# q and k transposed together, their parts placed by DMA, and x split by token half, in an attention and two-MLP kernel

### Which function is being tuned?

```python
def _attn_ref(q, k, v, tau):                     # q, k, v: 4 x 8 x 576 x 64
    scale = 1.0 / np.sqrt(q.shape[-1])
    scores = scale * np.matmul(q, k.transpose(0, 1, 3, 2))
    thresh = np.max(scores, axis=-1, keepdims=True) - tau
    scores = np.where(scores >= thresh, scores, -1000000000.0)
    scores = scores - np.max(scores, axis=-1, keepdims=True)
    attn = np.exp(scores)
    attn = attn / (np.sum(attn, axis=-1, keepdims=True) + 1e-09)
    return np.matmul(attn, v)

x = attention output, as 2304 tokens x 512
h = (x @ w1) * (x @ w2) @ w3                     # w1, w2: 512 x 1024, w3: 1024 x 1024
x = h @ w_out                                    # 1024 x 512
h = x @ w_in                                     # 512 x 2048
g = h * (1.0 / (1.0 + np.exp(-h)))
out = g @ w_out2                                 # 2048 x 512
```

### What was edited?

q and k of a head are loaded side by side (64 columns each) and transposed without having been split, in four transposes and one of 64 rows. ScalarE evicts the hi part, with a scale per partition (1/8 for the rows of q, 1 for those of k), VectorE the lo part into `qk_lo`. Five DMAs inside SBUF, in two steps, then build `k_st` and the lower half of `q_st`. All of it is in slot 0 of a head, where k's part was in slot 1. The splits of x are made by token half, each with semaphores of its own, in other slots; the first half's dense products wait for their half and, after batch 0, "a" for w1 alone.

```diff
-    qk_nat, _ = place("qk_nat", [P, 2, NT, 2 * D], F32R)
-    qk_raw = qk_nat[:, :, :, :].bitcast(F32)
+    qk_nat, _ = place("qk_nat", [P, NT, 2 * D], F32)
+    qk_lo, _ = place("qk_lo", [P, S], F32R)
...
     plan_window:
-                plan[s] += [("q", 0), ("k", 0), ("qk", 0)]
+                plan[s] += [("qk", 0), ("qkr", 0)]
             if t == 0 and (b < B - 1 or h + 1 < H):
-                plan[s] += [("q", h + 1)]
-            if t == 1 and s > 0 and (b < B - 1 or h + 1 < H):
-                plan[s] += [("k", h + 1), ("qk", h + 1)]
+                plan[s] += [("qk", h + 1), ("qkr", h + 1)]
...
-            if t == 1 and len(plan[s]) > 2:
+            if t == 0 and len(plan[s]) > 2:
                 plan[s][1], plan[s][2] = plan[s][2], plan[s][1]
...
     sp_load_qk:
-            sp.dma_start(qk_raw[:, n, 0:FULL, D:2 * D],
+            cols = slice(n * D, (n + 1) * D)
+            sp.dma_start(qk_nat[:, 0:FULL, cols],
...
-    def sp_swap_k(sp, b, h):
+    def sp_place_qk(sp, b, h):
         odd = h % 2
+        top, low = slice(0, D), slice(D, P)
         sp_until(sp, *read(b, *head_jobs(h)))
-        sp.dma_start(k_st[0:D, odd, 1, :].bitcast(F32), k_st[D:P, odd, 0, :].bitcast(F32)).then_inc(k_swapped[odd], 16)
-        sp.dma_start(k_st[D:P, odd, 1, :].bitcast(F32), k_st[0:D, odd, 0, :].bitcast(F32)).then_inc(k_swapped[odd], 16)
+        for to in (k_st[top, odd, 0, :], k_st[low, odd, 1, :]):
+            sp.dma_start(to.bitcast(F32), q_st[low, odd, 0:S].bitcast(F32)).then_inc(k_hi_placed, 16)
+        for to in (k_st[top, odd, 1, :], k_st[low, odd, 0, :]):
+            sp.dma_start(to.bitcast(F32), qk_lo[low, :].bitcast(F32)).then_inc(qk_placed[odd], 16)
+        sp_until(sp, (k_hi_placed, 32 * (b * H + h + 1)))
+        sp.dma_start(q_st[low, odd, 0:S].bitcast(F32), qk_lo[top, :].bitcast(F32)).then_inc(qk_placed[odd], 16)
...
     sp_window:
-            if t == 1 and s > 0 and head_there(b, h + 1):
+            if t == 0 and s >= 0 and head_there(b, h + 1):
...
     pe_scores:
-            pe.wait_ge(k_swapped[odd], 32 * (b * (H // 2) + h // 2 + 1))
+            pe.wait_ge(k_hi_placed, 32 * (b * H + h + 1))
+            pe.wait_ge(qk_placed[odd], 48 * (b * (H // 2) + h // 2 + 1))
...
     pe_job:
-        if kind in ("q", "k"):
-            pe.wait_ge(qk_hi_made, 2 * (b * H + i) + 1 + (kind == "k"))
-            pe.wait_ge(qk_lo_made, 2 * (b * H + i) + 1 + (kind == "k"))
+        if kind == "qk":
+            for n in range(2):
+                pe.wait_ge(qk_landed[n], 32 * (b * H + i + 1))
             for t in range(FULL):
-                last = nc.tensor.transpose(acc[:, t * P:(t + 1) * P], qk_nat[:, "qk".index(kind), t, :].bitcast(F32), ident[:, :])
-        elif kind == "qk":
-            for n in range(2):
-                last = nc.tensor.transpose(acc[:, n * P:(n + 1) * P], qk_nat[:, n, FULL, :].bitcast(F32), ident[:, :])
+                last = nc.tensor.transpose(acc[:, t * P:(t + 1) * P], qk_nat[:, t, :], ident[:, :])
+        elif kind == "qkr":
+            last = nc.tensor.transpose(acc[:, 0:REM], qk_nat[0:REM, FULL, :], ident[0:REM, 0:REM])
...
-            if kind == "a" and i == 0 and m == 0:
-                pe.wait_ge(w_hi_made, 4 * KX)
-                pe.wait_ge(w_lo_made, 4 * KX)
+            if i == 0 and m == 0:
+                pe.wait_ge(w_hi_made, 2 * KX if kind == "a" else 4 * KX)
+                pe.wait_ge(w_lo_made, 2 * KX if kind == "a" else 4 * KX)
...
-                    pe.wait_ge(x_hi_made, 2 * (KX * (b - 1) + kt) + i + 1)
-                    pe.wait_ge(x_lo_made, 2 * (KX * (b - 1) + kt) + i + 1)
+                    pe.wait_ge(x_hi_made[i], KX * (b - 1) + kt + 1)
+                    pe.wait_ge(x_lo_made[i], KX * (b - 1) + kt + 1)
...
     act_job (act_split_qk and pool_split_qk, and their calls, are gone):
-        if kind == "q":
+        if kind in ("qk", "qkr"):
             since(act, scores_ready, (b * H + i - 1) * NT)
-            nc.scalar.mul(q_st[:, odd, 0:FULL * P], acc[:, :], SCALE).then_inc(bank_free[bank], 1)
-        elif kind == "k":
-            since(act, k_swapped[odd], 32 * (b * (H // 2) + i // 2))
-            nc.scalar.copy(k_st[:, odd, 0, 0:FULL * P], acc[:, :]).then_inc(bank_free[bank], 1)
-        elif kind == "qk":
-            nc.scalar.mul(q_st[:, odd, FULL * P:S], acc[:, 0:REM], SCALE)
-            nc.scalar.copy(k_st[:, odd, 0, FULL * P:S], acc[:, P:P + REM]).then_inc(bank_free[bank], 1)
+            to = slice(0, FULL * P) if kind == "qk" else slice(FULL * P, S)
+            nc.scalar.mul(q_st[:, odd, to], acc[:, 0:to.stop - to.start], qk_scale[:, :]).then_inc(qk_hi_made, 1)
...
     dve_job:
+        if kind in ("qk", "qkr"):
+            to = slice(0, FULL * P) if kind == "qk" else slice(FULL * P, S)
+            dve.wait_ge(qk_hi_made, 2 * (b * H + i) + (1 if kind == "qk" else 2))
+            since(dve, qk_placed[(i - 1) % 2], 48 * (b * (H // 2) + (i + 1) // 2))
+            nc.vector.scalar_tensor_tensor(out=qk_lo[:, to], in0=acc[:, 0:to.stop - to.start], scalar=qk_scale[:, :],
+                                           in1=q_st[:, i % 2, to].bitcast(F32), op0=ALU.mult,
+                                           op1=ALU.subtract).then_inc(bank_free[bank], 1)
...
     act_x_hi and pool_x_lo now make one token half e of one pair at a call, in the slots of:
-    X_SLOTS = (SLOTS - 2, SLOTS - 1, SLOTS, LAST)
+    def x_pieces(b, s):
+        now = (W2_REST + 1, W2_REST + 2, W2_REST + 3, LAST) if b == 0 else (16, 23, 33, LAST)
+        pieces = [(b, pair, 0) for pair in range(KX) if now[pair] == s]
+        if b > 0:
+            pieces += [(b - 1, pair, 1) for pair in range(KX) if s == FIRST + pair]
+        if b == B - 1:
+            pieces += [(b, pair, 1) for pair in range(KX) if s == (SLOTS - 2, SLOTS - 1, SLOTS, LAST)[pair]]
+        return pieces
```

More of the change, by code:

```diff
@@ L133, in build_kernel @@
     thr_add, _ = place("thr_add", [P, 1], F32)
+    qk_scale, _ = place("qk_scale", [P, 1], F32)
     den_add, _ = place("den_add", [P, 1], F32)
@@ L159, in build_kernel @@
     sem = nc.alloc_semaphore
+    scale_made = sem("scale_made")
     consts_made, ident_made, cleared = sem("consts_made"), sem("ident_made"), sem("cleared")
@@ L164, in build_kernel @@
     wo_landed, w3_landed = [sem(f"wo_landed{n}") for n in range(4)], sem("w3_landed")
-    k_swapped = [sem("k_swapped0"), sem("k_swapped1")]
+    k_hi_placed, qk_placed = sem("k_hi_placed"), [sem("qk_placed0"), sem("qk_placed1")]
     u_stored = [sem("u_stored0"), sem("u_stored1")]
-    qk_hi_made, qk_lo_made = sem("qk_hi_made"), sem("qk_lo_made")
+    qk_hi_made = sem("qk_hi_made")
     v_hi_made, v_lo_made = sem("v_hi_made"), sem("v_lo_made")
@@ L176, in build_kernel @@
     tmp_made = sem("tmp_made")
-    x_hi_made, x_lo_made = sem("x_hi_made"), sem("x_lo_made")
+    x_hi_made = [sem("x_hi_made0"), sem("x_hi_made1")]
+    x_lo_made = [sem("x_lo_made0"), sem("x_lo_made1")]
     ab_hi_made, ab_lo_made = sem("ab_hi_made"), sem("ab_lo_made")
@@ L296, in head_jobs @@
     def head_jobs(h):
-        return [(kind, h) for kind in ("q", "k", "qk")]
+        return [(kind, h) for kind in ("qk", "qkr")]
     def slots(b):
@@ L332, in sp_until @@
     def sp_until(sp, *waits):
-        wait_aside(sp, (cleared, 2), *waits)
+        wait_aside(sp, (cleared, 1), *waits)
     def sp_load_qk(sp, g):
@@ L338, in sp_load_qk @@
             head = one_head(src, g)
-            sp.dma_start(qk_raw[:, n, 0:FULL, D:2 * D],
+            cols = slice(n * D, (n + 1) * D)
+            sp.dma_start(qk_nat[:, 0:FULL, cols],
                          head[0:FULL * P].rearrange("(t p) d -> p t d", p=P)).then_inc(qk_landed[n], 16)
-            sp.dma_start(qk_raw[0:REM, n, FULL, D:2 * D], head[FULL * P:S]).then_inc(qk_landed[n], 16)
+            sp.dma_start(qk_nat[0:REM, FULL, cols], head[FULL * P:S]).then_inc(qk_landed[n], 16)
     def sp_load_v(sp, g, odd):
@@ L376, in sp_start @@
     def sp_start(sp):
-        sp.wait_ge(cleared, 2)
+        sp.wait_ge(cleared, 1)
         sp_load_qk(sp, 0)
@@ L383, in sp_start @@
         wait_all(sp, ready(0, *head_jobs(0)))
-        sp_swap_k(sp, 0, 0)
+        sp_place_qk(sp, 0, 0)
         sp_load_qk(sp, 1)
@@ L411, in sp_window @@
                     sp_load_qk(sp, b * H + h + 2)
-                sp_swap_k(sp, b, h + 1)
+                sp_place_qk(sp, b, h + 1)
             if t == 2 and s > 0 and head_there(b, h + 1):
@@ L431, in sp_tail @@
             wait_read(sp, B - 1, ("pv", H - 1, e))
-        sp.wait_ge(x_hi_made, 2 * KX * B)
-        sp.wait_ge(x_lo_made, 2 * KX * B)
+        for e in range(2):
+            sp.wait_ge(x_hi_made[e], KX * B)
+            sp.wait_ge(x_lo_made[e], KX * B)
         for kt in range(KX):
@@ L617, in pe_chunk @@
             last.then_inc(o_ready, 1)
-    def act_split_qk(act, g, n):
-        act.wait_ge(qk_landed[n], 32 * (g + 1))
-        nc.scalar.copy(qk_nat[:, n, :, 0:D], qk_raw[:, n, :, D:2 * D]).then_inc(qk_hi_made, 1)
     def w_piece(n):
```

(47 more changed lines are left out.)

### Where does the old version spend its time?

How to read it: one execution, slowest core, us unless ns; L and a number is a source line. 1 busy time by engine, 2 the same in 40 slices (tenths; PEclk the granted TensorE clock), 3 DMA queues, 4 the chain that set the end, 5 groups by cost and what they waited for, 6 DMA issues and landing times.

```text
span 1128.1 us, 22461 instructions
## 1 busy us (share of the span) xinstructions
PE 1071.6 (95%) x7680; PEld 1018.6 (90%) x7680; DVE 549.1 (49%) x1477; ACT 529.0 (47%) x1223; POOL 550.5 (49%) x869
## 2 busy tenths in 40 slices
PE   4898896999999999999999999999999999999998
PEld 3787785999999999999999899989899898898997
DVE  3767766777777767777677340252121121121220
ACT  4555656665666656576566341323132141231330
POOL 5555558665667656586555421473142251332421
PEclk9999998999999999999999999999999999999999
DMA  7312312122212131212120120600001001001000
GB/s 248 86 47 73 84 46 74 29 49 55 52 47 56 32 76 28 61 44 55 44 60 22 53 119 17 208 10 29 23 16 37 9 28 37 9 28 37 5 14 19
DMA packets 84312, 58.29 MB, mean 52 GB/s; under 512 B 63488, under 2 KB 72192, under 8 KB 83712
## 3 DMA queue, kind: packets, MB, share of 16 engines
q1 hardware_dynamic: 84224, 57.17, 18.0%
HBM read 38.27 MB, written 9.44 MB: 42 GB/s over the span
## 4 chain that ended last, share of the span: by engine, by line
PE 87%; DVE 3%; ACT 3%; issue 3%; POOL 2%; DMA 1%; SPq 0%; ACTq 0%; POOLq 0%; DVEq 0%
PE acc_ps L537 17%; PE tr_ps L615 17%; PE sc_ps L598 17%; PE acc_ps L549 9%; PE sc_ps L469 6%; PE acc_ps L522 6%; PE tr_ps L483 5%; PE acc_ps L567 4%; PE acc_ps L498 2%; PE acc_ps L507 1%; DVE prob L841 1%; DVE neg_max L827 1%; DMA k_st<-k_st 1%; PE acc_ps L524 1%; DVE w3t_lo L890 1%
## 5 line engine op out<-in xcount | busy, mean ns | idle before, releaser
L1031 POOL TENSOR_TENSOR g_lo<-gate,g_hi 128x256 fp32r<-128x256 f32 x144 | 107.8, 751 | 244.6 <-ACT g_hi L803 244.5
L966 POOL TENSOR_SCALAR prob<-prob,row_inv,p_add 128x576 f32<-128x576 f32 (+1 forms) x160 | 132.3, 827 | 135.8 <-DVE row_inv L856 135.7
L794 ACT ACTIVATE sig<-sc_ps 128x256 f32<-128x256 f32 x144 | 55.4, 384 | 256.4 <-PE sc_ps L598 256.4
L598 PE MATMUL sc_ps<-u_hi,wi_hi 128*128 128x256 f32 x576 | 162.1, 281 | 1.4 <-DVE gate L937 1.4
L537 PE MATMUL acc_ps<-x_hi,w_hi 128*128 128x288 f32 x512 | 157.0, 307 | 5.6 <-POOL x_lo L1001 2.9
L598 PE MATMUL sc_ps<-u_lo,wi_hi 128*128 128x256 f32 x576 | 161.9, 281 | 0.0
L598 PE MATMUL sc_ps<-u_hi,wi_lo 128*128 128x256 f32 x576 | 161.8, 281 | 0.0
L537 PE MATMUL acc_ps<-x_lo,w_hi 128*128 128x288 f32 x512 | 151.5, 296 | 0.0
L537 PE MATMUL acc_ps<-x_hi,w_lo 128*128 128x288 f32 x512 | 151.4, 296 | 0.0
L841 DVE SCALAR_TENSOR_TENSOR prob<-sc_ps,thresh,prob 128x576 f32<-128x576 f32 (+1 forms) x160 | 129.5, 809 | 20.8 <-ACT prob L642 20.8
L469 PE MATMUL sc_ps<-k_st,q_st 128*128 128x288 f32 x640 | 121.8, 314 | 17.7 <-DVE prob L841 11.4
(11 more groups left out here) (95 smaller groups left out, 2599.1 us busy)
## 6 DMA issues: line engine op xcount, KB each, us to landing
k_st<-k_st SPq DMA_DIRECT2D x64, 144.0 KB, 2.5
u_dram<-u_sb SPq DMA_DIRECT2D x32, 144.0 KB, 1.8
u_raw<-u_dram SPq DMA_DIRECT2D x9, 512.0 KB, 3.8
out_dram<-o_sb SPq DMA_DIRECT2D x18, 256.0 KB, 2.0
qk_nat<-in_q_dram SPq DMA_DIRECT2D x32, 128.0 KB, 2.1
qk_nat<-in_k_dram SPq DMA_DIRECT2D x32, 128.0 KB, 2.4
v_raw<-in_v_dram SPq DMA_DIRECT2D x32, 128.0 KB, 2.2
w_row<-in_moe_w_dram SPq DMA_DIRECT2D x8, 512.0 KB, 3.8
```

The source lines that it names most:

```text
L598: last = nc.tensor.matmul(sc_ps[:, m // 2 % 2, m % 2, 0:CH], w[:, m * P:(m + 1) * P], x[:, kt, :], start=(kt == 0 and n == 0), stop=(kt == ...
L966: nc.gpsimd.tensor_scalar(p, p, row_inv[0:m, s % 2:s % 2 + 1], p_add[0:m, :], ALU.mult, ALU.add).then_inc(normed, 1)
L1031: nc.gpsimd.tensor_tensor(g_lo[:, m, :], gate[:, m % 2, :], g_hi[:, m, :].bitcast(F32), ALU.subtract).then_inc(g_lo_made, 1)
```

### What were the times without the change?

| what | value |
|---|---|
| time, median of 3 runs | 1126.43 us (1125.14 to 1127.1) |
| the profiled execution's own time | 1129.93 us |
| its span | 1128.1 us |
| TensorE matmul busy | 1071.6 us, 95% |
| VectorE busy | 549.1 us, 49% |
| ScalarE busy | 529.0 us, 47% |
| GpSimd busy | 550.5 us, 49% |
| mean granted clock | 0.991 |
| DMA queue q1 | 84224 packets, 57.17 MB |

### Did it help?

The edit cost 0.85% of the run time.

| | before | after |
|---|---|---|
| time, median | 1126.51 us (4 runs) | 1135.01 us (1134.17 to 1139.17, 4 runs) |
| ratio, 95% interval | 1 | 1.0085 (1.0058 to 1.0111) |
| span of the profiled execution | 1128.1 us | 1137.3 us |
| VectorE busy | 549.1 us | 573.8 us |
| ScalarE busy | 529.0 us | 493.5 us |

The account below looks back on a forecast made before the run. The prediction took TensorE's instruction stream to set the time of batches 1 to 3. Its terms, -11 - 2 - 4 + 5 + 2 = -10 us, gave 1116.5 us, range 1107 to 1128.

Parts of the forecast that it names:

- The change's new waits cost 5 us: Light slots before the masked score tiles: VectorE gets about 0.9 us more a head, +5 us allowed for new waits.
- The strongest way to the other side: Late VectorE masks hold TensorE 0.7 us a head in 32 heads; placements wait behind weight loads; 1132 us; slower 0.14.
- Fewer transposes a head are worth 11 us in batches 1 to 3: Full stretch, 24 heads: six of ten transposes go, a head falls from 0.96 to about 0.50 us, -11 us.
- Batch 0 gains 2 us: Batch 0, where VectorE and ScalarE steps leave TensorE idle: fewer transposes count only -2 us.
- x by halves gains 4 us at the end of batch 0: After batch 0: only half of x and w1 needed before the first dense product, TensorE idle 11.2 us there; -4 us.
- The start costs 2 us, only in the first head: Start: placement takes two DMA legs in series, about 2.5 us each; only the very first head pays, about +2 us.
- The copies, two legs in series, have about two slots of room: Placement of each head: starts a slot sooner, roughly two slots remain before the scores need it.

Follow-up runs that it names:

- VectorE's part later: Kernel after the change, VectorE alone taking the remainder rows' lo part after the mask, maximum and denominator of slot 1: 1136.03 us, ratio 1.0083.
- the start alone: Kernel after the change, with a tiny early scaled activation on ScalarE and six w1 and w2 loads behind the second head's copies: 1135.31 us, ratio 1.0102.

### Why was the prediction wrong?

It said 1116.5 us (1107 to 1128), 10 us faster; measured were 1135.01 us, 8.5 us slower by the medians, ratio 1.0085.

**The main cause of the slowdown** is where the small transpose of the 64 remainder rows of q and k stands: as the last job of slot 0, behind a dense product, with two in-order queues tied to it. VectorE has to take that transpose's lo part before its next mask, and stood still for it 31.0 us in 22 heads; TensorE has to issue it before the next score products, while its bank is freed only by VectorE. With that job moved to the head of slot 1, and nothing else changed, the kernel took 1122.66 us, a ratio of 0.9958 to the kernel before: 14 us back. With the job left in slot 0 and only the two orders changed (VectorE: mask first; TensorE: scores first) it took 1120.62 us, 0.9968; with VectorE's order alone 1136.03 us, 1.0083, and with TensorE's alone 1137.57 us, 1.0120.

In the traces, read by the start of each head's first score products (the lag: after less before), the change is 4.9 us late at the second head (forecast +2), loses 2.8 us more in batch 0 (-2), gains 5.5 us at its end (-4) and loses 8.8 us in batches 1 to 3 (-11 + 5 = -6). The last is the largest miss, and both of its terms failed.

Point by point:

- *The change's new waits cost 5 us: VectorE gets 0.9 us more a head just before the tiles that it must mask.* This is the step that failed first. The place was right, the mechanism and the size wrong. The work alone, put into the kernel before, cost nothing (1125.82 us, ratio 1.0002). What cost was the wait that the new instruction brings into an in-order queue, up to 2.3 us a head, together with the same small job standing ahead of TensorE's scores. With both orders changed, batches 1 to 3 gained 4.3 us where the change lost 8.8 us: these waits cost about 13 us, not 5. I had read the diff's list of jobs for what each engine does, and not for what each has to stand still for. The strongest way to the other side (VectorE late with its masks, 0.7 us a head, and the first placements behind the weight loads, 1132 us) came near in the number and named both places, but it blamed the load. The work itself was 0.74 + 0.28 us a head, and VectorE's share rose to 76%, not 80%; the 0.63 us that it was sized from was a mean over two shapes.
- *Fewer transposes a head are worth 11 us in batches 1 to 3, since TensorE sets the time there.* This failed too: with the waits out of the way it was 4.3 us. The count was off without harm (five transposes of a head go, 160 matmuls in 32 heads, not six), and the size was right for half of the heads: those whose slot 0 holds an "a" product (12 matmuls) gained 0.47 to 0.53 us each once the small job was out of the way, against 0.46 forecast. But those whose slot 0 holds a "u" product (24 matmuls) gained nothing even with both orders changed (+0.20 us, or +0.06 us without the four that wait for copies). A stretch in which TensorE is 99.7% busy only says that its work covers the waits. The transposes of k that the change removes stood in slot 1, between the score products and the product with v. In "u" heads slot 1 has no other job, and the way from those scores to the product with v was 2.68 us before and 2.74 us with both orders changed, so something other than TensorE's work sets it; in "a" heads it fell from 4.26 to 3.71 us. No run put work back there to test it by itself. I had counted the gain for each head alike.
- *Batch 0 gains 2 us.* It lost 2.8 us behind head 1. With the job in slot 1 it gained 2.5 us there instead (lag 4.9 us at head 1, 2.4 us at head 8), so the same job is behind it. Much of it came by way of the clock: between heads 4 and 5 the lag grew by 3.5 us, and from 110 to 130 us the mean granted clock was 0.84 after, where it was 1.00 before. That is 20 * 0.16 = 3.2 us of full speed (an estimate). It fell after a wait of 1.9 us for the bank of the small transpose. With the job in slot 1 the clock stayed at 1.00 there and the lag at 1.8 us.
- *x by halves gains 4 us at the end of batch 0.* Right: that part alone moved batch 1 forward by 3.8 us and the kernel to 1122.07 us, ratio 0.9956.
- *The start costs 2 us, only in the first head.* It cost 3.1 us for the first scores and 4.9 us for those of the second head. Missed were ScalarE's table load, which nothing covers any more, and, in the sum, the second leg of the copies behind the weight loads. The trace has the load at 1.28 us. The Trainium skill, "ScalarE: Activation LUTs", in "What ACT_TABLE_LOAD costs", gives about 1283 ns for it: the trace agrees. With both taken away the second head was 5.1 us sooner and head 31 4.1 us sooner, but the kernel's time, 1135.31 us, did not show it, while the second MLP took 2.7 us longer in that run for a reason that is not shown.
- *The copies, two legs in series, have about two slots of room.* In the change this held: in batches 1 to 3 no wait for them is recorded, though one head's scores start 0.09 us behind the last landing. It was less room than it sounded: with the job one slot later, scores wait up to 1.4 us for the last copy.

### What carries over to other kernels?

Before adding an evict or a split to an in-order queue, write down what it waits for and what stands behind it; a short instruction that waits 2 us in front of a critical one costs more than 1 us of work that waits for nothing. Where one job ties two queues together, undoing one order can show nothing or even a loss, so test both at once before the theory is dropped. And work taken from the bounding engine counts only where that engine has something else ready: in the heads here whose slot ends in a dependency chain the removed work was filler, and its removal gained nothing.

### What did the runs show that was not expected?

- The waits between pipelined matmuls are hidden in part: the small transpose that started 0.45 us behind its forerunner instead of 0.13 shows no idle time in the view of waits, since a matmul of 288 columns is recorded as 0.30 us long. Distances between starts show it. They also show that the small transpose is not cheap: 0.20 us from its start to the next one's, where the pair of full transposes that it replaces took 0.14 us.
- The granted clock of batch 0 was lower in the slower kernel. Mean over the stretch, last but two of the columns, before and then after:

```profile
110.00:130.00 20.00, 17.94 (x146) 17.05 (x145) 14.76 (x42) 12.81 (x28) 11.25 (x19) 1.00 0.26 65
```

```profile
110.00:130.00 20.00, 17.93 (x120) 16.86 (x121) 12.60 (x37) 9.82 (x22) 8.63 (x14) 0.84 0.45 113
```

  A mean of 0.84 is a stretch of which about a third ran at the lower level, 1.2 instead of 2.4 GHz. TensorE is busy as long in both, and does 146 matmuls in one and 120 in the other. Just ahead of this stretch TensorE had waited 1.9 us for VectorE in the kernel after. In all three kernels in which TensorE issues the small transpose ahead of the scores in slot 0 (the change, VectorE's part later, the start alone) the lag grows by 3.5 to 3.6 us between heads 4 and 5, at a mean clock of 0.84 and 0.83 from 110 to 130 us in the first two and of 0.52 from 105 to 110 us in the third; with TensorE's scores first, alone or with both orders changed, by 1.5 us, at a mean clock of 0.94 and 0.96 from 110 to 130 us; with the job in slot 1 not at all, at 1.00.
